# Second feed-forward layer in tiles of 512 tokens instead of 384, its input's split halves held once

### What does this kernel compute?

```
B, H, S, D = 4, 8, 576, 64               # attention, 2304 tokens in all
out_d  = softmax attention on q, k, v averaged over groups of 4 positions, repeated 4 times
out_l  = softmax attention on the positions with abs(i - j) < 4
x      = (out_d + out_l) as (2304, 512)
h      = x @ w_in;  g = h / (1 + exp(-h));  x2 = g @ w_out        # layer 1, d_ff 2048
h      = x2 @ w_in2;  g = s * relu(h)**2 + b;  out = g @ w_out2   # layer 2, d_ff 2048
```

### Which lines change?

Layer 2 works on 4 tiles of 512 tokens and one of 256. A down block then has 4 x 3 matmuls (2 x 3 in the last tile). x2_hl holds the halves once instead of twice. The high halves of the next tile are made by ScalarE after the last relu of this tile, two chunks ahead of the last block's g_high and two behind; the low halves are made by VectorE after its last block, not by GpSimd. An up block 0 waits chunk by chunk. The rings have three blocks of 512 instead of four of 384. sb_col takes 256 bytes instead of 8, and so what stands behind it moves.

```diff
-T2 = 384
+T2 = 512
 N2 = NT // T2
 NJ2 = T2 // P
+T2_LAST = NT - N2 * T2
+NJ2_LAST = T2_LAST // P
-RING = 4
+RING = 3
-        sb_col = sb("sb_col", [P, 2])
+        sb_col = sb("sb_col", [P, 64])
-        x2_hl = sb("x2_hl", [P, 2, 2, C, T2], F32R, z)
+        x2_hl = sb("x2_hl", [P, 2, C, T2], F32R, z)
...
 tensor:
-                def up2(t, par, f, first):
+                def up2(t, f, first, T):
                     l = L[1]
-                    if f == 0:
-                        pe.wait_ge(x2_ready, C * t + C)
                     pe.wait_ge(l.t_ready, t * NF + f + 1)
                     for c in range(C):
+                        if f == 0:
+                            pe.wait_ge(x2_ready, C * t + c + 1)
                         for n, (wp, xp) in enumerate(PASSES):
-                            last = pe.matmul(pH[:, f % 2, 0:T2], w_in[:, wp, c, f * P:(f + 1) * P],
-                                             x2_hl[:, par, xp, c, :], start=c + n == 0, stop=c == C - 1 and n == 2)
+                            last = pe.matmul(pH[:, f % 2, 0:T], w_in[:, wp, c, f * P:(f + 1) * P],
+                                             x2_hl[:, xp, c, 0:T], start=c + n == 0, stop=c == C - 1 and n == 2)
...
-                def down2(t, f, first):
+                def down2(t, f, first, nj):
-                    for j in range(NJ2):
+                    for j in range(nj):
-                        if f == 0 and first and j == NJ2 - 1:
-                            pe.wait_ge(L[0].y_evac, C * N1 + C)
...
-                tile2(0, 0, first=True)
-                with pe.Fori(0, N2 // 2 - 1) as i:
-                    tile2(2 * i + 1, 1)
-                    tile2(2 * i + 2, 0)
-                tile2(N2 - 1, 1)
+                tile2(0, first=True)
+                with pe.Fori(1, N2) as t:
+                    tile2(t)
+                tile2(N2, T=T2_LAST)
...
 scalar:
-                        if f == NF // 2:
-                            x2_high(0, 0)
+                        if NF // 2 <= f < NF // 2 + C:
+                            x2_high(0, [f - NF // 2])
...
                     for f in range(NF):
                         sc.wait_ge(l.h_ready, t * NF + f + 1)
-                        sc.activation(act[:, f % RING, :], pH[:, f % 2, 0:T2], ACT.Relu).then_inc(l.t_ready, 1)
-                        g_high(l, t, f, 0, T2)
+                        sc.activation(act[:, f % RING, 0:T], pH[:, f % 2, 0:T], ACT.Relu).then_inc(l.t_ready, 1)
+                        if f == NF - 1 and ahead:
+                            x2_high(t + 1, range(0, C // 2), ahead)
+                        g_high(l, t, f, 0, T)
-                        if f == 4 and not last:
-                            x2_high(t + 1, 1 - par)
+                    if ahead:
+                        x2_high(t + 1, range(C // 2, C), ahead)
...
 vector:
+                def x2_low(t, chunks, T=T2):
+                    for c in chunks:
+                        ve.wait_ge(x2_hi, C * t + c + 1)
+                        split_lo(ve, x2_hl[:, 1, c, 0:T], x2_f[:, c, 0:T], x2_hl[:, 0, c, 0:T], x2_ready)
+
                 for f in range(NF):
                     gate1(N1 - 1, f)
+                    if NF // 2 <= f < NF // 2 + C:
+                        x2_low(0, [f - NF // 2])
...
+                    if ahead:
+                        x2_low(t + 1, range(C), ahead)
...
 gpsimd:
-                        if f == 4 and not last:
-                            x2_low(t + 1, 1 - par)
```

More of the change, by code:

```diff
@@ L156, in __init__, with piece @@
                 self.bias, self.total, self.rcp = (st[:, n:n + NJ + 1] for n in range(0, 3 * (NJ + 1), NJ + 1))
-        st_odd = act[0:TQ, 1, SD + DQ:SD + DQ + 16]
+        ring = act[:].rearrange("p r t -> p (r t)")
+        at = [0]
+        def piece(partitions, columns):
+            at[0] += columns
+            return ring[0:partitions, at[0] - columns:at[0]]
+        st_odd = piece(TQ, 16)
         works = [Work(pS, pO, prob[:], prob_d[:], pT[:], pdT[:], st[:], o_down[:]),
[L160 to L163, removed]
+                 Work(pY[:, 2], pY[:, 3], piece(TQ, NJ * KW).rearrange("p (j k) -> p j k", k=KW), piece(DQ, SD),
+                      piece(KW, HALF), piece(KC, 2 * DQ).rearrange("p (c q) -> p c q", c=2), st_odd, piece(P, DQ))]
         def startup(n):
@@ L365, in _, with load_x2 @@
                 tile1(N1 - 2, (HALVES - 1, 1, B - 1))
-                def load_x2(t, stored):
+                def load_x2(t, stored, T=T2):
                     sp.wait_ge(x2_stored, 16 * stored)
                     sp.wait_ge(x2_ready, C * t)
-                    sp.dma_start(x2_f[:], x2_v[:, :, bass.ds(t * T2, T2)]).then_inc(x2_loaded, 16)
+                    sp.dma_start(x2_f[:, :, 0:T], x2_v[:, :, bass.ds(t * T2, T)]).then_inc(x2_loaded, 16)
                 for f in range(WSLOTS):
@@ L388, in _, with store_out @@
                 store_x2(N1 - 1)
-                def tile2(t, last=False):
-                    if not last:
-                        load_x2(t + 1, N1)
-                    for j in range(NJ2):
[L395 to L403, removed]
-                for j in range(NJ2):
-                    sp.wait_ge(out_stored[j], 16 * N2)
+                def store_out(t, j):
+                    sp.wait_ge(L[1].y_evac, NJ2 * t + j + 1 + NJ2)
+                    sp.dma_start(out_v[bass.ds(t * NJ2 + j, 1)].rearrange("a p m -> p (a m)"),
+                                 o_sb[:, j]).then_inc(out_stored[j], 16)
+                load_x2(1, N1)
+                for j in range(NJ2):
+                    store_out(0, j)
+                with sp.Fori(1, N2 - 1) as t:
+                    load_x2(t + 1, N1)
+                    for j in range(NJ2):
+                        store_out(t, j)
+                load_x2(N2, N1, T2_LAST)
+                for j in range(NJ2):
+                    store_out(N2 - 1, j)
+                for j in range(NJ2_LAST):
+                    store_out(N2, j)
+                for j in range(NJ2):
+                    sp.wait_ge(out_stored[j], 16 * (N2 + 1 if j < NJ2_LAST else N2))
             @block.tensor
@@ L608, in down2, with tile2 @@
                             last.then_inc(l.y_ready, 1)
-                def tile2(t, par, first=False):
+                def tile2(t, first=False, T=T2):
                     for f in range(NF):
-                        up2(t, par, f, first)
+                        up2(t, f, first, T)
                         if f >= 2:
-                            down2(t, f - 2, first)
-                    down2(t, NF - 2, first)
-                    down2(t, NF - 1, first)
+                            down2(t, f - 2, first, T // P)
+                    down2(t, NF - 2, first, T // P)
+                    down2(t, NF - 1, first, T // P)
                 pe.wait_ge(L[0].g_ready, N1 * NF + 2)
-                tile2(0, 0, first=True)
-                with pe.Fori(0, N2 // 2 - 1) as i:
-                    tile2(2 * i + 1, 1)
-                    tile2(2 * i + 2, 0)
-                tile2(N2 - 1, 1)
+                tile2(0, first=True)
+                with pe.Fori(1, N2) as t:
+                    tile2(t)
+                tile2(N2, T=T2_LAST)
             @block.scalar
@@ L742, in tile1, with x2_high @@
                     evacuate(unit(h, H - 1))
-                def x2_high(t, par):
+                def x2_high(t, chunks, T=T2):
                     sc.wait_ge(x2_loaded, 16 * t + 16)
-                    for c in range(C):
-                        copy(x2_hl[:, par, 0, c, :], x2_f[:, c, :]).then_inc(x2_hi, 1)
+                    for c in chunks:
+                        copy(x2_hl[:, 0, c, 0:T], x2_f[:, c, 0:T]).then_inc(x2_hi, 1)
                 def last_tile1():
@@ L771, in _, with y_out2 @@
                 y_out1(N1 - 1)
-                def y_out2(t):
-                    for j in range(NJ2):
+                def y_out2(t, nj=NJ2):
+                    for j in range(nj):
                         sc.wait_ge(L[1].y_ready, NJ2 * t + j + 1)
@@ L777, in y_out2, with tile2 @@
                         copy(o_sb[:, j, :], pY[:, j, :]).then_inc(L[1].y_evac, 1)
-                def tile2(t, par, last=False):
+                def tile2(t, T=T2, ahead=T2):
                     l = L[1]
@@ L784, in tile2 @@
                         sc.wait_ge(l.h_ready, t * NF + f + 1)
-                        sc.activation(act[:, f % RING, :], pH[:, f % 2, 0:T2], ACT.Relu).then_inc(l.t_ready, 1)
-                        g_high(l, t, f, 0, T2)
+                        sc.activation(act[:, f % RING, 0:T], pH[:, f % 2, 0:T], ACT.Relu).then_inc(l.t_ready, 1)
+                        if f == NF - 1 and ahead:
+                            x2_high(t + 1, range(0, C // 2), ahead)
+                        g_high(l, t, f, 0, T)
                         if f < LAG_OUT and isinstance(t, int) and t == 0:
                             fill_out(1, NF - LAG_OUT + f)
-                        if f == 4 and not last:
```

(31 more changed lines are left out.)

### What did one profiled run look like?

How to read it: one execution, slowest core, us unless ns; L and a number is a source line. 1 busy time by engine, 2 the same in 40 slices (tenths; PEclk the granted TensorE clock), 3 DMA queues, 4 the chain that set the end, 5 groups by cost and what they waited for, 6 DMA issues and landing times.

```text
span 985.3 us, 18201 instructions
## 1 busy us (share of the span) xinstructions
PE 974.8 (99%) x6641; PEld 937.3 (95%) x6641; DVE 450.4 (46%) x1117; ACT 376.0 (38%) x1179; POOL 379.7 (39%) x406
## 2 busy tenths in 40 slices
PE   9999999999999999999999999999999999999998
PEld 8899999999999999999999999999999999999997
DVE  5578556565565655555554553222232232222221
ACT  5665433433433434434334653233232232332322
POOL 6777444443444434343432424224242242242222
PEclk9999999999999999999999999999999999999999
DMA  7655212222221222212212541010020100100000
GB/s 183 167 160 166 79 46 65 63 57 56 72 64 38 80 56 55 81 38 63 73 40 85 172 128 51 1 65 1 0 66 1 64 0 0 64 0 0 33 1 33
DMA packets 71721, 60.70 MB, mean 62 GB/s; under 512 B 24288, under 2 KB 61152, under 8 KB 71648
## 3 DMA queue, kind: packets, MB, share of 16 engines
q1 hardware_dynamic: 71648, 59.69, 21.0%
HBM read 50.23 MB, written 9.44 MB: 61 GB/s over the span
## 4 chain that ended last, share of the span: by engine, by line
PE 89%; DVE 5%; ACT 2%; issue 1%; DMA 1%; SPq 1%; POOL 0%; ACTq 0%; DVEq 0%
PE pH L588 21%; PE pY L605 20%; PE pH L530 17%; PE pY L535 16%; PE pO L473 4%; PE pS L430 3%; PE pO L469 2%; DVE w_in_hl L230 2%; PE pO L446 2%; PE pS L433 1%; ACT w_in_hl L630 1%; DVE w_out_hl L230 1%; DVE act L861 1%; PE pO L449 1%; ACT pS L641 1%
## 5 line engine op out<-in xcount | busy, mean ns | idle before, releaser
L230 POOL TENSOR_TENSOR g_hl<-act,g_hl 128x288 fp32r<-128x288 f32 (+1 forms) x224 | 200.7, 896 | 580.4 <-ACT g_hl L630 580.4
L535 PE MATMUL pY<-g_hl,w_out_hl 128*128 128x288 f32 x1536 | 246.9, 300 | 0.9 <-POOL g_hl L230 0.9
L530 PE MATMUL pH<-x_hl,w_in_hl 128*128 128x288 f32 x1518 | 236.7, 300 | 2.6 <-issue 1.5
L588 PE MATMUL pH<-x_hl,w_in_hl 128*128 128x384 f32 x1152 | 217.1, 339 | 0.0
L535 PEld LDWEIGHTS pY<-g_hl,w_out_hl 128*128 128x128 f32 x1536 | 213.3, 188 | 1.1 <-POOL g_hl L230 1.1
L530 PEld LDWEIGHTS pH<-x_hl,w_in_hl 128*128 128x128 f32 x1518 | 210.7, 189 | 3.0 <-issue 3.0
L588 PEld LDWEIGHTS pH<-x_hl,w_in_hl 128*128 128x128 f32 x1152 | 205.1, 188 | 6.5
L605 PE MATMUL pY<-w_out_hl,g_hl 128*128 128x512 f32 x864 | 209.4, 389 | 0.0
L630 ACT ACTIVATE g_hl<-act 128x288 fp32r<-128x288 f32 (+1 forms) x224 | 107.3, 479 | 235.6 <-DVE act L977 121.1
L605 PEld LDWEIGHTS pY<-w_out_hl,g_hl 128*128 128x128 f32 x864 | 161.1, 188 | 27.1
L975 DVE TENSOR_TENSOR act<-act 128x384 f32<-128x384 f32 x96 | 60.3, 629 | 276.4 <-ACT act L785 276.4
(11 more groups left out here) (105 smaller groups left out, 899.4 us busy)
## 6 DMA issues: line engine op xcount, KB each, us to landing
qk_f<-qk SPq DMA_DIRECT2D x32, 292.0 KB, 3.1
vd_f<-vp SPq DMA_DIRECT2D x64, 144.0 KB
stage_in<-w_in SPq DMA_DIRECT2D x32, 256.0 KB, 3.1
stage_out<-w_out SPq DMA_DIRECT2D x32, 256.0 KB, 3.0
v_f<-vp SPq DMA_DIRECT2D x96, 51.0 KB
qk_f<-qk SPq DMA_DIRECT2D x64, 72.0 KB, 2.3
x_scratch<-y_sb SPq DMA_DIRECT2D x8, 576.0 KB, 4.1
x_f<-x_scratch SPq DMA_DIRECT2D x6, 768.0 KB, 4.5
```

The lines of the kernel that those rows point to most:

```text
L230: eng.tensor_tensor(lo, full, hi.bitcast(F32), ALU.subtract).then_inc(signal, 1)
L530: last = pe.matmul(pH[:, f % 2, 0:T1], w_in[:, wp, c, f * P:(f + 1) * P], x1[:, par, mp, c, :], start=c + n == 0, stop=c == C - 1 and n == 2)
L535: last = pe.matmul(pY[:, c, 0:T1], w_out[:, wp, f, c * P:(c + 1) * P], g_hl[:, f % RING, mp, 0:T1], start=f + n == 0, stop=f == NF - 1 and ...
L588: last = pe.matmul(pH[:, f % 2, 0:T2], w_in[:, wp, c, f * P:(f + 1) * P], x2_hl[:, par, xp, c, :], start=c + n == 0, stop=c == C - 1 and n ...
```

### What were the times without the change?

| | before |
|---|---|
| median of 3 runs (lowest to highest) | 987.46 us (985.04 to 989.64) |
| profiled execution, own time | 987.38 us |
| profiled execution, span | 985.3 us |
| PE busy | 974.8 us (99%) |
| PEld / DVE / ACT / POOL busy | 937.3 / 450.4 / 376.0 / 379.7 us |
| granted TensorE clock, mean | 0.998 of 2.4 GHz |
| layer 2, up matmuls (1152, of 384 columns) | first start 582.4 us, last 975.3 us |
| layer 2, down matmuls (864, of 512 columns) | first start 588.6 us, last 981.4 us |

### What did the forecast say?

The prediction took PE to bound layer 2, with blocks following one another without a gap. Its sum was 987.5 - 6.4 (ups) + 0.8 (tile changes) = 981.9 us, likely between 978 and 986.5 us.

### Did it help?

New time over old: 0.9932, so faster.

| | before | after |
|---|---|---|
| median (5 runs each, side by side) | 986.44 us (985.04 to 989.64) | 980.41 us (979.54 to 980.76) |
| profiled execution, own time | 987.38 us | 980.76 us |
| profiled execution, span | 985.3 us | 978.8 us |
| first up of layer 2 starts at | 582.52 us | 582.13 us |
| layer 2, from there to the end of its last down block | 399.26 us | 393.52 us |

The ratio is 0.9932, with a 95% interval of 0.9913 to 0.9951: 6.0 us less by the medians. The spans of the two profiled executions are 6.5 us apart, and layer 2 gives 5.74 us of these.

What follows compares the result with a forecast made beforehand.

Steps and rivals of the forecast that it cites:

- layer 2 is bound by PE, the columns stay, and 192 matmuls drop out: Layer 2: PE runs without a gap; downs stay 864, ups become 960 instead of 1152, each matmul carrying 0.013 to 0.017 us extra.
- ups of 512 columns cost what downs of 512 columns cost, 0.227 us: Layer 2 up blocks: the 768 ups of 512 columns were priced at the measured down price, 0.227 us each.
- The slower case: Layer 2: moved operand at its new place costs 0.240 us, 10 us in all, tile changes stall 1 us each; 991 us, slower 0.09.
- The term of 6.4 us for the ups: Layer 2 up matmuls: 197.1 us in all instead of 203.5 us, so 6.4 us less.
- The 0.8 us for stalls: Layer 2's four tile changes and last tile: allowance of 0.8 us, as halves are held once and down blocks barely cover the last chain.

### Why the time came out as forecast, and which step of the reasoning failed

The forecast was 981.9 us, 5.6 us less than the 987.5 us it started from. Measured were 980.41 us against 986.44 us before, 6.0 us less.

**The main cause.** Layer 2 is bound by the matmul engine without a gap, and went from 399.26 to 393.52 us: 5.74 us less, where the medians of the kernel differ by 6.0. Two things had to come together: tiles of 512 tokens, and a place of their input x2_hl whose distance from the weights w_in is a multiple of 256 bytes. Then a matmul of 512 columns costs 0.2267 us in the up blocks (h = x2 @ w_in2) and in the down blocks (out = g @ w_out2) alike.

| layer 2, us | x2_hl at the old place | x2_hl at the new place |
|---|---|---|
| tiles of 384 | 399.3 | 401.1 |
| tiles of 512 | 400.4 | 393.5 |

The whole kernel went the same way. With the place put back and the 512 tiles kept, up blocks of 12 took 2.80 instead of 2.72 us, down blocks 2.76, and the kernel 988.9 us beside 987.1 us for the kernel before. With the place alone, at 384 tokens, it took 988.1 us. With all but the tile size it took 986.96 us. Only both gained: 980.4 us, and 980.2 us with every buffer moved by the same 128 bytes.

**The step "layer 2 is bound by PE, the columns stay, and 192 matmuls drop out"** held as bookkeeping and not as a cause. The columns alone take 368.6 us at 2.4 GHz before and after. What lies on top fell from 30.6 us over 2016 matmuls (15.2 ns each) to 24.9 us over 1824 (13.6 ns each). But with the 512 tiles and the old place the same 1824 matmuls carried 31.8 us, 17.4 ns each: there the dropped matmuls saved nothing.

**The step "ups of 512 columns cost what downs of 512 columns cost, 0.227 us"** came out at 0.2267 us, but it had failed as reasoning. The prediction took what a matmul costs above its columns, 13 to 17 ns, for a property of the matmul, and so would have forecast the same gain without the move of x2_hl. The runs show that the two operands' places set it as well: 18.3 ns on average (5.56 us for 24 matmuls, less 5.12) with the old place, 13.3 ns (5.44 us) with the new one. The price of the downs, on which the forecast built, came from a pair of buffers that already stood a multiple of 256 bytes apart (w_out_hl at 82048, g_hl at 147584); that the ups got such a place in the same change was luck as far as the prediction goes.

**The slower case** was named: a dear new place, at 0.240 us for each up, with 1 us of stall at each tile change. The dearest up measured was 2.80 / 12 = 0.233 us, and it was the old place that was dear. The case was also added up wrong: 10 us and four times 1 us on top of 987.5 - 6.4 make 995 us and not 991.

**The term of 6.4 us for the ups** came out as it stood: 64 blocks of 2.72 us and 16 of about 1.43 us give 197.0 us, forecast 197.1 us.

**The 0.8 us for stalls** came out at 0.65 us, for the most part not as stalls. At the tile changes nothing was lost: the last low half of g was there after 4.5 us (forecast 4.6) and the low halves of x2 after 5.6 us (forecast 7.8; VectorE made the four in 3.59 us and not in 5.4). The last tile of 256 tokens took the 0.65 us. Some 0.4 us of it is a price and no wait: its down blocks of 6 cost 1.39 us rather than 1.36, with no wait of PE or its weight loads in the profile. Only the last 0.25 us are the stall that was forecast: the last three down blocks took 4.33 us for 18 matmuls where 4.08 would do. Their weight loads waited 0.33 us for GpSimd's low half, as only 2.7 us of other matmuls covered that chain.

**What the forecast left out:** the wider sb_col also moved x1_hl, and 16 attention slots of layer 1 went from 138.74 to 138.53 us, with 138.74 us again when sb_col was put back. Over 56 slots this is about 0.7 us. All of layer 1 may have gained more. Layer 2 started at 582.52 us in the kernel before, and at 580.37 us in the kernel with all but the tile size, at the same mean clocks (0.98 in the first 100 us, 1.00 after); with 512 tiles and one clock (0.97, then 1.00) it started at 584.15 us with the old place and at 582.15 us with all buffers shifted. That is 2 us in both pairs; where the rest of them arises is open, and single executions show it. In the profiled execution of the changed kernel a clock of 0.98 between 200 and 300 us took most of it back.

**What stays open.** At 384 columns, too, the matching place made an up cheaper within a long run, 0.1733 instead of 0.1767 us. But each switch between ups and downs then cost 0.02 to 0.04 us, and a pair of blocks 4.18 us instead of 4.16. In the changed kernel no such cost shows: 12 matmuls take 2.72 us and 36 take 8.16. Why it comes at 384 columns with the matching place, and at 512 columns with the others, no run here shows. The slices of x2_hl are 1536 bytes apart at 384 columns and 2048 at 512, both multiples of 256; whether that difference decides was not tried.

The Trainium skill, page "TensorE: Matmul & The Clock Gate", section "Back-to-back issue gap", puts an isolated matmul at its columns plus about 2.5 ns, 216 ns for 512 columns, and a stream of pairs of weight load and matmul at about 131 ns for 512 columns. This case's stream of float32r matmuls, each with a weight load of its own, agrees with neither: 226.7 ns at best and 233 ns at worst on the average of a block, and the measurement decides. On page "SBUF — State Buffer" of the Trainium skill, section "Who interferes with whom", the moved operand and the weight load have read ports of their own, independent of each other. The runs here do not show which part of the chip makes the two depend on each other, but moving g_hl, the weights of the down blocks, by 128 bytes cost 2.80 instead of 2.72 us per down block.

### What carries over to other kernels?

Where matmuls follow one another without a gap, compare the spacing of starts with columns / 2.4 GHz, and treat what is left as something that can be tuned: try the stationary and the moved operand at the same remainder by 256 bytes. Time the whole pair of blocks and not one of them: at 384 columns the ups gained by it and the pair lost. Time a new tile size at two or three places before judging it; here the same tiles of 512 were 0.7% faster than the kernel before at one place, 0.2% at a place 128 bytes on, and 0.2% slower at the old one. A small buffer that is made wider or narrower moves all that stands behind it, in stages that the change was not about.

### What did the runs show of the hardware that was not expected?

- Spacing of 512-column float32r matmuls in the up blocks, by the distance of x2_hl from w_in_hl (remainder by 256 bytes): 0 gives 226.7 ns, 128 gives 232.5 ns (2.79 us for 12), 32 gives 233.3 ns (2.80 us for 12). It goes by the distance and not by the address: with all buffers moved by 128 bytes it stayed 226.7 ns. Only these three remainders were measured. That 256 is the step, and not 512, fits the changed kernel: x2_hl stands 180992 bytes from w_in_hl (256 more than a multiple of 512), g_hl 65536 bytes from w_out_hl (a multiple of 512), and both blocks cost 226.7 ns a matmul.
- The next block pays too, once for each switch and not for each matmul. With x2_hl at its old place the down blocks, untouched themselves, took 2.76 instead of 2.72 us for 12 and 8.20 instead of 8.16 us for 36. With g_hl moved, the up blocks took 2.76 us for 12 and 8.17 us for 36.
- At 384 columns the old and the new place of x2_hl gave 176.7 and 175.0 ns for ups on the average of a block (2.12 and 2.10 us for 12), and 226.7 and 231.1 ns for the downs beside them (2.04 and 2.08 us for 9): the downs lost 0.04 us where the ups gained 0.02. Within a run of 36 the further ups at the new place cost 173.3 ns.
